# Token tiles of five units (488 columns) in place of four (392) in the dense part of a long convolution with a feed-forward block

**Profile.** The page is one execution under the profiler, slowest core; times in us unless marked ns, Lnnn a source line. Parts: engine busy times, 40 slices in busy tenths (PEclk is TensorE's granted clock), DMA queues, the critical chain, the costliest instruction groups (busy, mean ns, idle before and its releaser), DMA issues.

```text
span 1764.4 us, 28563 instructions
## 1 busy us (share of the span) xinstructions
PE 1713.2 (97%) x9518; PEld 1633.5 (93%) x9518; DVE 1076.2 (61%) x1993; ACT 829.4 (47%) x1768; POOL 13.3 (1%) x23
## 2 busy tenths in 40 slices
PE   8878899999989999999999999999999999999999
PEld 3777888788879999999999999999999999999999
DVE  3644389999945555555555555555555555555554
ACT  2222466778834444444444444444444444444444
POOL 0000000001100000000000000000000000000000
PEclk9988999999989999999999999999999999999999
DMA  7888768998631111111111111111111111111110
GB/s 245 264 256 260 242 185 236 300 309 246 183 102 42 46 42 42 46 55 47 56 46 42 42 42 46 55 53 50 46 42 42 42 49 51 59 43 46 42 42 15
DMA packets 163110, 180.65 MB, mean 102 GB/s; under 512 B 10722, under 2 KB 134556, under 8 KB 163068
## 3 DMA queue, kind: packets, MB, share of 16 engines
q1 hardware_dynamic: 163068, 180.12, 33.4%
HBM read 122.80 MB, written 57.28 MB: 102 GB/s over the span
## 4 chain that ended last, share of the span: by engine, by line
PE 91%; DMA 5%; DVE 2%; issue 1%; ACT 1%; SPq 1%; DVEq 0%; ACTq 0%
PE f_ps L583 10%; PE o_ps L598 10%; PE f_ps L584 10%; PE o_ps L599 10%; PE o_ps L597 10%; PE f_ps L585 10%; PE a_ps L516 4%; PE b_ps L548 4%; PE x_ps L523 3%; PE y_ps L578 3%; PE x_ps L524 3%; PE x_ps L525 3%; PE y_ps L577 3%; DMA spill<-sp_sb 2%; DMA xvb<-in_xv 1%; DMA bd<-Bs 1%
## 5 line engine op out<-in xcount | busy, mean ns | idle before, releaser
L856 DVE SCALAR_TENSOR_TENSOR gl<-f_ps,gh 128x392 fp32r<-128x392 f32 x1024 | 579.4, 566 | 532.7 <-ACT gh L716 527.9
L716 ACT ACTIVATE gh<-f_ps 128x392 fp32r<-128x392 f32 x1024 | 509.5, 498 | 679.7 <-PE f_ps L585 673.5
L583 PE MATMUL f_ps<-zh,w1h 128*128 128x392 f32 x1024 | 354.3, 346 | 1.9 <-DVE zl L848 1.9
L598 PE MATMUL o_ps<-gl,w2h 128*128 128x392 f32 x1024 | 351.5, 343 | 0.0
L599 PE MATMUL o_ps<-gh,w2l 128*128 128x392 f32 x1024 | 350.4, 342 | 0.0
L584 PE MATMUL f_ps<-zl,w1h 128*128 128x392 f32 x1024 | 350.3, 342 | 0.0
L597 PE MATMUL o_ps<-gh,w2h 128*128 128x392 f32 x1024 | 349.7, 342 | 0.1
L585 PE MATMUL f_ps<-zh,w1l 128*128 128x392 f32 x1024 | 347.9, 340 | 0.0
L583 PEld LDWEIGHTS f_ps<-zh,w1h 128*128 128x128 f32 x1024 | 193.3, 189 | 2.1 <-issue 2.1
L584 PEld LDWEIGHTS f_ps<-zl,w1h 128*128 128x128 f32 x1024 | 192.7, 188 | 0.0
L585 PEld LDWEIGHTS f_ps<-zh,w1l 128*128 128x128 f32 x1024 | 192.6, 188 | 0.0
(11 more groups left out here) (66 smaller groups left out, 1745.9 us busy)
## 6 DMA issues: line engine op xcount, KB each, us to landing
xvb<-in_xv SPq DMA_DIRECT2D x64, 392.0 KB
fm<-dft SPq DMA_DIRECT2D x91, 256.0 KB, 3.0
bd<-Bs SPq DMA_DIRECT2D x91, 256.0 KB, 3.5
pq<-bd SPq DMA_DIRECT2D x124, 182.0 KB
spill<-sp_sb SPq DMA_DIRECT2D x48, 288.0 KB, 5.4
A<-spill SPq DMA_DIRECT2D x36, 384.0 KB, 5.3
xgb<-in_xg SPq DMA_DIRECT2D x64, 196.0 KB, 3.4
out<-ob SPq DMA_DIRECT2D x64, 196.0 KB, 1.9
```

What stands on the lines that cost most here:

```text
L583: pe.matmul(ps, w1h[:, w], zh[:, b, :], start=True, stop=False)
L598: pe.matmul(ps, w2h[:, j, :], gl[:, q, :], start=False, stop=False)
L716: act.activation(gh[:, j % 4, :], f_ps[:, j % 4, 0:T], ACT.Relu).then_inc(gh_ready, 1)
L856: dve.scalar_tensor_tensor(gl[:, j % 4, :], f_ps[:, j % 4, 0:T], 0.0, gh[:, j % 4, :].bitcast(F32), ALU.max, ALU.subtract)\
```

**Old kernel.**

- median of 3 runs: 1765.71 us (1765.37 to 1766.15)
- profiled execution, its own time: 1766.17 us
- span of its trace: 1764.4 us
- mean granted TensorE clock: 0.986 of full speed
- busy share TensorE, its weight loads, VectorE, ScalarE: 97%, 93%, 61%, 47%
- 600 to 1700 us: granted clock, busy share TensorE, VectorE, ScalarE: 1.00, 100%, 58%, 45%
- chain that ended last, by engine: PE 91%, DMA 5%, DVE 2%

**Computes.**

```python
B, S, D, F = 2, 12480, 128, 2048
h_filt = (np.maximum(pos_emb @ w1, 0.0) @ w2) * np.exp(-0.01 * np.arange(S))[:, None]
u = x * v
y = irfft(rfft(u, n=2 * S, axis=1) * rfft(h_filt, n=2 * S, axis=0), n=2 * S, axis=1)[:, :S]
t = (x * y).reshape(B * S, D)                 # 24960 tokens
h = t @ moe_w_in                              # 128 -> 2048
g = np.maximum(h, 0) + alpha * np.minimum(h, 0)
return g @ moe_w_out                          # 2048 -> 128
```

**Change tried.** The dense part is written out in full, as 52 tiles: 4 units in the first and in the last three, 5 in the other 48, counted through both batch entries, so that a tile can span two parts (a part is four units of one batch entry) and two tables `d3`. Units whose last token lies past the end of the sequence have 97 columns instead of 98, except one in a tile where the sum would be odd; the 48 tiles have 488 columns each and the other four 390, together 24984 where 64 x 392 is 25088. The buffers of a tile have 512 columns of room; `pq` and `bb` have four buffers in place of two, `d3` three in place of one. The sums and differences of a part are two VectorE instructions in place of four, with the row order reversed by the access pattern, after chunks 1 and 3 of the tile ahead. The next tile's convolution moves from chunk 4 to chunk 6, its gating from 6 to 8, `zh` from 8 to 10, `zl` from 10 to 12. Gate input and output in HBM are one row of columns.

```diff
-T = GN * ROWS
 NG = N2 // GN
+PART = GN * ROWS
+UNITS = NG * B * GN
+SIZES = [GN] + [GN + 1] * 48 + [GN] * 3
+STARTS = [sum(SIZES[:i]) for i in range(len(SIZES) + 1)]
+NT = len(SIZES)
+T = 512
+
+
+def unit_widths():
+
+    widths = []
+    for i in range(NT):
+        tile = [ROWS - u % GN // 2 for u in range(STARTS[i], STARTS[i + 1])]
+        if sum(tile) % 2:
+            tile[tile.index(ROWS - 1)] = ROWS
+        widths += tile
+    return widths
+
+
+WIDTHS = unit_widths()
+COLS = [sum(WIDTHS[:u]) for u in range(UNITS + 1)]
+RINGS = 4
+D3S = 3
...
-            d3 = sb(c, "d3", [K1, GN, 2, ROWS])
+            d3 = sb(c, "d3", [K1, D3S, GN, 2, ROWS])
             xgb = sb(c, "xgb", [128, 2, T])
             mh = sb(c, "mh", [128, D], F32R)
             ml = sb(c, "ml", [128, D], F32R)
-            pq = sb(c, "pq", [K1, 2, 2, 2, 2, D])
-            bb = sb(c, "bb", [K1, 2, 2, 2, 2, D])
+            pq = sb(c, "pq", [K1, RINGS, 2, 2, 2, D])
+            bb = sb(c, "bb", [K1, RINGS, 2, 2, 2, D])
...
             def load_table(g):
 
-                sp.dma_start(d3[:, :, :, :], dft3[g]).then_inc(d3_loaded, 16)
-
-            def load_gate(g, b):
-
-                sp.dma_start(xgb[:, b, :], xg[:, g, b, :]).then_inc(xg_loaded[b], 16)
+                if g >= D3S:
+                    sp.wait_ge(conv_ready, tile_of(2 * GN * (g - D3S + 1) - 1) + 1)
+                sp.dma_start(d3[:, g % D3S, :, :, :], dft3[g]).then_inc(d3_loaded[g % D3S], 16)
+
+            def load_gate(i):
+
+                if i >= 2:
+                    sp.wait_ge(zf_ready, i - 1)
+                sp.dma_start(xgb[:, i % 2, 0:width(i)], xg[:, columns(i)]).then_inc(xg_loaded[i % 2], 16)
...
+            def load_rows(c, t, slot, n, row):
+
+                sp.dma_start(pq[:, c % RINGS, t, :, slot:slot + n, :], bd[:, :, c % 2, row:row + n, :])\
+                  .then_inc(pq_loaded[c % RINGS], 16)
+
+            def load_part(c):
+                g = c // 2
+                if c >= RINGS:
+                    sp.wait_ge(bb_ready, c - RINGS + 1)
+                if g < NG - 1:
+                    load_rows(c, 0, 0, 2, g * 2 + 1)
+                    load_rows(c, 1, 0, 2, g * 2 + 65)
+                else:
+                    load_rows(c, 0, 0, 1, 63)
+                    load_rows(c, 1, 0, 1, 127)
+                    load_rows(c, 0, 1, 1, 0)
+                    load_rows(c, 1, 1, 1, 64)
+
+            def store_tile(i):
+                sp.wait_ge(o_evac, i + 1)
+                sp.dma_start(out[:, columns(i)], ob[:, i % 2, 0:width(i)]).then_inc(o_stored[i % 2], 16)
+
+            for i in range(3):
+                for c in parts_from(i):
+                    load_part(c)
+            for i in range(NT):
+                if 1 <= i < NT - 1:
+                    load_gate(i + 1)
+                for g in tables_from(i + 3) if i + 3 < NT else []:
+                    if g >= 2:
+                        load_table(g)
+                for c in parts_from(i + 3) if i + 3 < NT else []:
+                    load_part(c)
+                if i >= 1:
+                    store_tile(i - 1)
+            store_tile(NT - 1)
...
-            def conv(g, b):
-
-                pe.wait_ge(bb_ready, g * 2 + (b + 1))
-                pe.wait_ge(d3_loaded, g * 16 + 16)
-                for n in range(GN):
-                    sign, pair = n // 2, n % 2
-                    if at(g, NG - 1) and pair:
-                        re, im_ = pq[:, b, sign, 0, 1, :], pq[:, b, sign, 1, 1, :]
+            def conv(i):
+
+                pe.wait_ge(bb_ready, (STARTS[i + 1] - 1) // GN + 1)
+                for g in sorted({u // (2 * GN) for u in range(STARTS[i], STARTS[i + 1])}):
+                    pe.wait_ge(d3_loaded[g % D3S], (g // D3S + 1) * 16)
+                for u in range(STARTS[i], STARTS[i + 1]):
+                    c, g, n = u // GN, u // (2 * GN), u % GN
+                    q, sign, pair = c % RINGS, n // 2, n % 2
+                    if g == NG - 1 and pair:
+                        re, im_ = pq[:, q, sign, 0, 1, :], pq[:, q, sign, 1, 1, :]
                     else:
-                        re, im_ = bb[:, b, 1 - sign, 0, pair, :], bb[:, b, sign, 1, pair, :]
-                    y = y_ps[:, n * ROWS:(n + 1) * ROWS]
-                    pe.matmul(y, re, d3[:, n, 0, :], start=True, stop=False)
-                    mm = pe.matmul(y, im_, d3[:, n, 1, :], start=False, stop=True)
+                        re, im_ = bb[:, q, 1 - sign, 0, pair, :], bb[:, q, sign, 1, pair, :]
+                    y = y_ps[:, COLS[u] - COLS[STARTS[i]]:COLS[u + 1] - COLS[STARTS[i]]]
+                    pe.matmul(y, re, d3[:, g % D3S, n, 0, 0:WIDTHS[u]], start=True, stop=False)
+                    mm = pe.matmul(y, im_, d3[:, g % D3S, n, 1, 0:WIDTHS[u]], start=False, stop=True)
                 mm.then_inc(conv_ready, 1)
 
-            def hidden(b, j):
-                ps, w = f_ps[:, j % 4, 0:T], slice(j * 128, (j + 1) * 128)
-                pe.matmul(ps, w1h[:, w], zh[:, b, :], start=True, stop=False)
-                pe.matmul(ps, w1h[:, w], zl[:, b, :], start=False, stop=False)
-                pe.matmul(ps, w1l[:, w], zh[:, b, :], start=False, stop=True).then_inc(f_ready, 1)
-
-            def linear_part(b):
-                ps = o_ps[:, b, 0:T]
-                pe.matmul(ps, mh[:, :], zh[:, b, :], start=True, stop=False)
-                pe.matmul(ps, mh[:, :], zl[:, b, :], start=False, stop=False)
-                pe.matmul(ps, ml[:, :], zh[:, b, :], start=False, stop=False)
-
-            def back(g, b, j):
-
-                pe.wait_ge(gl_ready, g * (2 * FC) + (b * FC + j + 1))
-                ps, q = o_ps[:, b, 0:T], j % 4
-                pe.matmul(ps, w2h[:, j, :], gh[:, q, :], start=False, stop=False)
-                pe.matmul(ps, w2h[:, j, :], gl[:, q, :], start=False, stop=False)
-                mm = pe.matmul(ps, w2l[:, j, :], gh[:, q, :], start=False, stop=(j == FC - 1))
+            def hidden(i, j):
+                ps, w, b = f_ps[:, j % 4, 0:width(i)], slice(j * 128, (j + 1) * 128), i % 2
+                high, low = zh[:, b, 0:width(i)], zl[:, b, 0:width(i)]
+                pe.matmul(ps, w1h[:, w], high, start=True, stop=False)
+                pe.matmul(ps, w1h[:, w], low, start=False, stop=False)
+                pe.matmul(ps, w1l[:, w], high, start=False, stop=True).then_inc(f_ready, 1)
+
+            def linear_part(i):
+                b = i % 2
+                ps, high, low = o_ps[:, b, 0:width(i)], zh[:, b, 0:width(i)], zl[:, b, 0:width(i)]
+                pe.matmul(ps, mh[:, :], high, start=True, stop=False)
+                pe.matmul(ps, mh[:, :], low, start=False, stop=False)
+                pe.matmul(ps, ml[:, :], high, start=False, stop=False)
+
+            def back(i, j):
+
+                pe.wait_ge(gl_ready, i * FC + j + 1)
+                ps, q = o_ps[:, i % 2, 0:width(i)], j % 4
+                high, low = gh[:, q, 0:width(i)], gl[:, q, 0:width(i)]
+                pe.matmul(ps, w2h[:, j, :], high, start=False, stop=False)
+                pe.matmul(ps, w2h[:, j, :], low, start=False, stop=False)
+                mm = pe.matmul(ps, w2l[:, j, :], high, start=False, stop=(j == FC - 1))
                 if j == FC - 1:
                     mm.then_inc(o_ready, 1)
 
-            def group(g):
-                for b in range(2):
-                    for j in range(2, FC):
-                        hidden(b, j)
-                        if j == 2:
-                            linear_part(b)
-                        back(g, b, j - 2)
-                        if j == 4 and not (at(g, NG - 1) and b):
-                            conv(g + b, 1 - b)
-
-                    for j in range(2):
-                        if not (at(g, NG - 1) and b):
-                            if j == 0:
-                                pe.wait_ge(z_ready, g * 2 + (b + 2))
-                            hidden(1 - b, j)
-                        back(g, b, FC - 2 + j)
-
-            conv(0, 0)
+            conv(0)
             pe.wait_ge(w1l_ready, WP)
             pe.wait_ge(z_ready, 1)
             hidden(0, 0)
             hidden(0, 1)
             pe.wait_ge(w2l_ready, WP)
             pe.wait_ge(ml_ready, 1)
-            with pe.Fori(0, NG - 2) as g:
-                group(g)
-            group(NG - 2)
-            group(NG - 1)
+            for i in range(NT):
+                for j in range(2, FC):
+                    hidden(i, j)
+                    if j == 2:
+                        if i >= 2:
+                            pe.wait_ge(o_evac, i - 1)
+                        linear_part(i)
+                    back(i, j - 2)
+                    if j == 6 and i + 1 < NT:
+                        conv(i + 1)
+                for j in range(2):
+                    if i + 1 < NT:
+                        if j == 0:
+                            pe.wait_ge(z_ready, i + 2)
+                        hidden(i + 1, j)
+                    back(i, FC - 2 + j)
...
```

(158 more changed lines are left out.)

**Forecast.** From about 505 us to the end TensorE was taken to bound the kernel. Fewer matmuls (19 us), fewer columns (4.3 us) and convolution matmuls (0.3 us) summed to 24 us off, giving 1742 us, range 1735 to 1753.

**Outcome.** Run time stayed within half a per cent, down by 0.27%.

The changed kernel takes 1762.4 us (median of 20 runs, 1755.8 to 1766.7) against 1766.0 us for the kernel before (20 runs, 1760.2 to 1772.4). The ratio is 0.9973, 95% interval 0.9962 to 0.9984: 3.6 us faster by the medians, clear of noise, and outside the range of the forecast (1735 to 1753), which had 24 us. The span of the profiled execution is 1761.0 us, before 1764.4.

A forecast was written before the change was run, and what follows sets the result against it.

The forecast's parts named there:

- What bounds the dense part: From about 505 us to the end, TensorE bounds the kernel: matmuls without idle time, clock at 2.4 GHz, stage 1251 us.
- VectorE's low half: In each wide tile, VectorE's low half grows from 566 to about 662 ns and keeps up with the matmuls.
- The number of matmuls: In the dense stage, 52 tiles in place of 64, so 1188 matmuls fewer, worth 19 us at 16 ns each.
- A fixed 16 ns over the columns of each: In each dense matmul, 16 of 179.4 ns looks fixed whatever the width; 1188 fewer matmuls save 19 us.
- The columns left out, 4.3 us: In the dense matmuls, columns fall from 25088 to 24984, which saves 4.3 us at 0.417 ns a column.
- The rival that the extra time grows with the columns, 1761 us: In the dense matmuls, the extra 16 ns grows with columns: only 5 us go, 1761 us; no separate chance given.
- 1 us for tiles in which two sets of sums fall together: In about twelve tiles two parts fall into one tile, for sums and differences; 1 us allowed.

**Why the prediction was wrong.**

The forecast was 1742 us, 24 us less than before; the kernel went from 1766.0 to 1762.4 us. The direction was right and the size was not. The main cause: the wider matmul of 488 columns costs 223.2 ns from start to start and not the 219.4 that a fixed price for each matmul gives.

Below, a matmul's price is its distance from start to start less its columns, at 0.417 ns each at the full clock. The dense stage is the stretch from the first linear matmul to the start of the last matmul.

**What bounds the dense part: right.** TensorE's matmuls follow one another without idle time before and after, at a granted clock of 1.00. VectorE's low half, forecast at 662 ns for 488 columns, measured 666, and no matmul waited for it from 600 to 1700 us.

**The number of matmuls: right.** 52 tiles in place of 64 remove 1188 matmuls.

**A fixed 16 ns over the columns of each: this step failed, and it is the main cause.** The forecast split a 392-column matmul of 179.4 ns into 163.3 for the columns and 16 that "looks fixed", and carried the 16 to 488 columns. At 488 columns the matmul cost 223.2 ns, 20 over the columns. On 4752 such matmuls the 3.8 ns more are 18 us, of the 19 that 1188 fewer matmuls were to save.

The support for a fixed price was thin. It was a 384-column matmul, whose 13 ns already lay 3 below those of 392, and an fp32 matmul, read as 14 ns over four times its columns; alone such a matmul is 5 ns over them (858 ns at 512 columns). No fp32r matmul wider than 392 columns was looked at.

Matmuls run alone show that the surplus does not come from ScalarE and VectorE: 488 columns cost 225.8 ns with nothing else running and 225.7 beside both busy throughout. Nor do the weight loads set the pace at these widths: with the same loads, matmuls of 256 columns start 120.0 ns apart. The chains also show no single price: 384 columns have 13.3 ns over the columns, 480 have 16.7, 488 have 22.5 and 490 have 15.8. In the kernel the surplus is spread more evenly. There 480 columns have 16.7, 490 have 18.2 and 488 have 19.9, so of the 3.8 ns that the forecast lacked about 2 are there at 490 columns too, and the rest belongs to 488. With the dense matmuls run on 480 of the 488 columns the kernel took 1732.2 us, and the dense stage fell by 31.6 us, where 8 columns fewer on 4752 matmuls are 16.

**The columns left out, 4.3 us: the sign was wrong.** With every column kept (490 a tile in place of 488) the kernel took 1759.9 us, and its dense stage was 6.2 us shorter, since a 490-column matmul cost 222.3 ns and a 488-column one 223.2. In tiles of four units it is plainer: 392 columns 177.7 ns and 1756.9 us (ratio to the kernel before 0.9949), 390 columns 180.0 ns and 1774.4 us (1.0031), 14.1 us apart in the dense stage.

**The rival that the extra time grows with the columns, 1761 us, lay outside the forecast's range. It came close by its number, not by its reason, and that was luck.** It gives 223.0 ns at 488 columns, where 223.2 was measured. But if the price grew so, 512 columns would cost 234 ns; alone they cost 226.7, with 13.3 over the columns, as at 256 (120.0 ns).

**What the forecast left at zero: the other parts of the change.** Tiles of four units with all 392 columns and buffers 392 columns apart keep only the written-out loop, the sums and differences in two instructions, and the extra buffers for their inputs and tables. That kernel took 1761.1 us. With 512 columns from buffer to buffer it took 1756.9. Of the matmul's 179.3 ns before, these two steps took 0.8 each. The forecast also allowed 1 us for tiles in which two sets of sums fall together, but its total of 24 us does not take it off; that is small against the miss.

The four steps, by the dense stage of one traced execution each:

```
                                                     dense stage us   step    ns a matmul
kernel before, 392 columns                               1248.0               179.3
loop written out, sums merged, more ring buffers         1243.4       -4.6    178.5
buffers 512 columns apart                                1238.5       -4.9    177.7
five units to a tile, 490 columns                        1238.4       -0.1    222.3
columns left out, 488 (the changed kernel)               1244.6       +6.2    223.2
```

The third step is what was forecast as 19 us: at 392 columns the price had become 14.4 ns, so 1188 matmuls fewer save 17.1 us, and at 490 columns the price is 18.2, which gives back 4752 x 3.8 ns = 18 us. In this order the whole gain of 3.4 us comes from parts of the change that have nothing to do with wider tiles. The order matters. With the columns left out first, tiles of four units have a stage of 1252.6 us (+14.1), and five units to a tile then take 8.0 us off it. Either way the two steps together, wider tiles and fewer columns, cost 6.1 us in the stage where the forecast had them gain 24. By time, the intervals of neighbouring steps overlap (ratios to the kernel before 0.9977, 0.9949, 0.9955 and 0.9973, each within about 0.002); that leaving columns out costs is clear by time only in tiles of four units (0.9949 against 1.0031).

Two things in the trace of the kernel before could have warned. In its stretch at half clock (granted 0.50 from 511 to 514 us) a 392-column matmul took 326.7 ns, exactly its columns, so the 16 ns are no constant of the instruction; that alone does not refute a price that is fixed at the full clock. And in the dense part neighbouring matmuls of one and the same width started 172 to 185 ns apart, nearly all of them, where a fixed price alone would give one distance.

What stays open: why the price differs from width to width. Alone it depends on the width, on where the moving operand starts (488 columns: 225.8 ns, and 220.0 from 8 columns further on), and on the weights' columns (64 in place of 128: 219.1 ns), but not on using several buffers, weights or PSUM banks, nor on the rows (64 in place of 128: 225.8). In the changed kernel, starts moved by 32 bytes took 1.1 ns from a matmul, less than alone, and the time did not tell the two apart. Why 490 columns cost 2.3 ns more in the kernel than alone, and 488 columns 2.6 less, is not shown. Whether the loop or something else gave the first 0.8 ns wasn't tried.

**What to carry to other kernels.**

Before a tile is widened to save matmuls, measure the matmul at the new width, with its operand type and its start addresses, in a bare chain and then in the kernel. Here the price rose from 14 ns at 392 columns to 18 at 490 in the kernel, which took back what fewer matmuls saved, and a cut from 392 to 390 columns made the kernel slower. The chain alone warns that widths differ, but its sizes do not carry over: 488 and 490 columns were 5.8 ns apart alone and 0.9 in the kernel. Compare start-to-start distances at several widths, not two that lie close together. And when a change has several parts, price the ones that "only" move buffers too, and try the steps in more than one order.

**What the runs showed of the hardware that was not expected.**

- Alone, at the widths in the two tables (256 to 512 columns), an fp32r matmul of 128 rows and 128 columns of weights costs 13.3 to 22.5 ns over its columns at the full clock (2.4 GHz). At half of it 392 and 390 columns, in the kernels, cost nothing over them. A bf16 matmul in the same chain costs 2.5 ns over them at 392, 488 and 512 columns.
- Within a chain the distances are uneven: at 480 columns they are 212 or 213 and 220 or 221 ns, and at 488 columns one in seven is 242 where the others are 221 to 227. In the changed kernel distances of 241 or 242 ns are 37 of 4383.
- 448 columns cost 206.7 ns in one chain and 202.7 in another, 496 columns 223.3 and 220.0: the price also depends on something that differs between two programs.
- ScalarE and VectorE at work in other PSUM banks don't change it: 177.3, 225.7 and 226.8 ns for 392, 488 and 512 columns, against 177.3, 225.8 and 226.7 alone.
